# Seven half-block products for eight in the gate and value layers of a two-MLP kernel

**Profiler page.** How to read it: one execution, slowest core, us unless ns; L and a number is a source line. 1 busy time by engine, 2 the same in 40 slices (tenths; PEclk the granted TensorE clock), 3 DMA queues, 4 the chain that set the end, 5 groups by cost and what they waited for, 6 DMA issues and landing times.

```text
span 1225.0 us, 15738 instructions
## 1 busy us (share of the span) xinstructions
PE 1202.2 (98%) x6624; PEld 984.7 (80%) x6624; DVE 436.7 (36%) x652; ACT 407.6 (33%) x666; POOL 61.4 (5%) x44
## 2 busy tenths in 40 slices
PE   5899999999999999999999999999999999999998
PEld 4688888888888888888888888888888888888887
DVE  5445443353344343334443223232223223222222
ACT  3555443443353353355552121122112112112111
POOL 5455000000000000000000000000000000000000
PEclk9999999999999999999999999999999999999999
DMA  7343111121121111212231010001001001000000
GB/s 238 98 136 117 69 36 48 35 91 35 35 82 56 36 70 48 61 69 96 94 118 46 1 69 1 1 5 65 1 1 69 1 1 69 1 1 35 1 1 35
DMA packets 24980, 63.33 MB, mean 52 GB/s; under 512 B 2768, under 2 KB 3152, under 8 KB 23376
## 3 DMA queue, kind: packets, MB, share of 16 engines
q1 hardware_dynamic: 21408, 50.80, 13.1%
q10 hardware_dynamic: 3504, 11.54, 2.4%
HBM read 49.74 MB, written 12.58 MB: 51 GB/s over the span
## 4 chain that ended last, share of the span: by engine, by line
PE 96%; ACT 1%; POOL 1%; DVE 1%; DMA 1%; issue 0%; SPq 0%; DVEq 0%; ACTq 0%
PE ps L370 18%; PE ps L372 18%; PE ps L371 18%; PE ps L395 8%; PE ps L396 7%; PE ps L397 7%; PE ps L431 5%; PE ps L432 5%; PE ps L430 5%; PE ps L363 2%; PE ps L351 2%; PE ps L338 2%; DMA first_k<-k_t 0%; POOL w_lo L298 0%; ACT pt_sb L494 0%; POOL y_sb L311 0%
## 5 line engine op out<-in xcount | busy, mean ns | idle before, releaser
L370 PE MATMUL ps<-x_hi,w_hi 128*128 128x512 f32 x888 | 349.5, 394 | 1.7 <-DVE x_lo L659 1.7
L372 PE MATMUL ps<-x_hi,w_lo 128*128 128x512 f32 x888 | 346.8, 391 | 0.0
L371 PE MATMUL ps<-x_lo,w_hi 128*128 128x512 f32 x888 | 346.5, 390 | 0.0
L370 PEld LDWEIGHTS ps<-x_hi,w_hi 128*128 128x128 f32 x888 | 167.1, 188 | 36.7 <-issue 2.0
L372 PEld LDWEIGHTS ps<-x_hi,w_lo 128*128 128x128 f32 x888 | 167.2, 188 | 35.5
L371 PEld LDWEIGHTS ps<-x_lo,w_hi 128*128 128x128 f32 x888 | 167.2, 188 | 34.0
L395 PE MATMUL ps<-hid_hi,w_hi 128*128 128x512 f32 x384 | 153.7, 400 | 1.8 <-DVE hid_lo L683 1.8
L396 PE MATMUL ps<-hid_lo,w_hi 128*128 128x512 f32 x384 | 150.1, 391 | 0.0
L397 PE MATMUL ps<-hid_hi,w_lo 128*128 128x512 f32 x384 | 149.7, 390 | 0.0
L720 DVE TENSOR_TENSOR hid<-ps,act_a 128x512 f32<-128x512 f32 x72 | 49.8, 692 | 264.0 <-ACT act_a L576 263.9
L576 ACT ACTIVATE act_a<-ps 128x512 f32<-128x512 f32 x72 | 43.0, 597 | 242.6 <-PE ps L372 242.6
(11 more groups left out here) (75 smaller groups left out, 1025.1 us busy)
## 6 DMA issues: line engine op xcount, KB each, us to landing
stage<-w SPq DMA_DIRECT2D x68, 256.0 KB, 2.7
k_sb<-k_t SPq DMA_DIRECT2D x20, 384.0 KB, 3.3
v_sb<-v_t SPq DMA_DIRECT2D x20, 384.0 KB, 3.5
x_scratch<-y_sb ACTq DMA_DIRECT2D x6, 1024.0 KB, 3.8
x_raw<-x_scratch SPq DMA_DIRECT2D x6, 1024.0 KB, 4.8
q_sb<-q_t SPq DMA_DIRECT2D x20, 256.0 KB, 2.7
out<-y_sb ACTq DMA_DIRECT2D x5, 1024.0 KB, 4.4
first_k<-k_t SPq DMA_DIRECT2D x4, 384.0 KB, 5.6
```

The source lines that it names most:

```text
L370: nc.tensor.matmul(bank, hi, x_hi[:, k, :], start=(k == 0), stop=False)
L371: nc.tensor.matmul(bank, hi, x_lo[:, k, :], start=False, stop=False)
L372: return nc.tensor.matmul(bank, lo, x_hi[:, k, :], start=False, stop=(k == DK - 1))
```

**Old kernel.**

| | us |
|---|---|
| median of 3 runs (lowest to highest) | 1227.18 (1226.72 to 1227.31) |
| the profiled execution | 1226.77 |
| its span in the profile | 1225.0 |
| TensorE matmuls busy | 1202.2 (98%), 6,624 of them |
| VectorE busy | 436.7 (36%) |
| ScalarE busy | 407.6 (33%) |
| GpSimd busy | 61.4 (5%) |

**Task.**

```python
def _moe_ref(x, w_in, w_out, s, b):             # 512 -> 2048 -> 512
    h = x @ w_in
    r = np.maximum(h, 0.0)
    g = s * (r * r) + b
    return (g @ w_out).astype(np.float32)

def _moe2_ref(x, w_gate, w_val, w_out):         # 512 -> 1536 -> 512
    g = x @ w_gate
    silu = g * (1.0 / (1.0 + np.exp(-g)))
    val = x @ w_val
    return (silu * val @ w_out).astype(np.float32)

def reference(**kwargs):
    ...
    attn_out = _attn_ref(**attn_kwargs)
    x = np.ascontiguousarray(attn_out.transpose(0, 2, 1, 3)).reshape(B * S, H * D)
    x = _moe_ref(x=x, **moe_kwargs)
    return _moe2_ref(x=x, **moe2_kwargs)
```

**Patch.** The second MLP takes blocks in pairs (0 with 3, 1 with 4, 2 with 5), three passes, and hidden tiles in pairs, six steps to a pass. A step's gate product is a matrix of two blocks by two tiles, with the 512 input features in two halves, so it is a 2 x 2 by 2 x 2 product of half blocks; it is computed by seven products (Strassen's scheme in Winograd's form) where eight stood, and the value product likewise. The sums of inputs and of weights that this takes are made by GpSimd, the sums of products partly by accumulation in PSUM and partly by VectorE. The weights are no longer kept split for the whole stage: each step reads its weights from DRAM and forms the sums and both parts anew, gate (half 0) and value (half 1) each 7 x 256 columns and output weights 1,024. Output products of a step go to a rotating PSUM bank and are added to a sum in SBUF by VectorE, and the finished sums are stored by the SyncE queue. During the last block of the first MLP the first step's gate weights and the first pair's input parts are prepared. The old functions of the second MLP, the DVE weight splits and the memory layout that held all weights are gone. Allocations, semaphores, loop of loads and the removed lines are left out below; "coming" marks the last step of a pass, "held" the first step of the next.

```diff
+W_PART = {1: 0, 2: 1, 4: 2, 5: 3, 6: 4, 7: 5, 3: 6}
+PASSES = NB // 2
+NP2 = NF2 // 2
+NSTEP = PASSES * NP2
+NY = 2 * NT
+KP = 2 * P
+STEP = [(0, 1), (0, 6), "y", (0, 2), (0, 7), "y", (0, 5), (0, 4), "y", (0, 3), (1, 1), "y", (1, 6), (1, 2), "y",
+        (1, 7), (1, 5), "y", (1, 4), (1, 3), "y", "y"]
...
+        in_ps = [[ps[:, i, :] for i in banks] for banks in ((4, 5, 6, 7), (5, 4, 6, 7))]
+        out_ps = [ps[:, i, :] for i in range(4)]
         mask_in_sem = [sem(f"mask_in_sem{i}") for i in range(2)]
...
+            def load_stage2(n, which):
+                if n:
+                    if which < 2:
+                        sp.wait_ge(wp_ready[which], 2 * n)
+                    else:
+                        sp.wait_ge(wo_ready, n)
+                sp.dma_start(stage2[:, which, :], w2[n % NP2, which]).then_inc(stage2_in[which], 16)
+            def load_x2(j):
+                if j:
+                    sp.wait_ge(xp_ready, part_count(j - 1, ORDER[-1]))
+                sp.wait_ge(stored, 16 * (j + PASSES + 1) + 16)
+                for side in range(2):
+                    sp.dma_start(x_in[:, side:4:2, :, :].rearrange("p a k t -> p a (k t)"),
+                                 x2[j + side * PASSES].rearrange("p (a c) -> p a c", a=2)).then_inc(x_in_sem, 16)
+            def store_out(j, i):
+                sp.wait_ge(out_added, NY * (NP2 * j + NP2 - 1) + i + 1)
+                sp.dma_start(out_v[j + i // NT * PASSES, i % NT], acc[:, i // NT, i % NT, :]).then_inc(out_stored, 16)
...
+            def weight_sums(n, half):
+                pool.wait_ge(stage2_in[half], 16 * (n + 1))
+                if n or half:
+                    pool.wait_ge(wp_ready[1 - half], 2 * n + 2 if half else 2 * n)
+                nc.gpsimd.tensor_tensor(s_of_part(0), part(half, 3), part(half, 2), ALU.add).then_inc(s_ready[half], 1)
+                nc.gpsimd.tensor_tensor(s_of_part(2), part(half, 0), part(half, 3),
+                                        ALU.subtract).then_inc(s_ready[half], 1)
+                pool.wait_ge(s_ready[half], 4 * n + 1)
+                nc.gpsimd.tensor_tensor(s_of_part(1), s_of_part(0), part(half, 0),
+                                        ALU.subtract).then_inc(s_ready[half], 1)
+                pool.wait_ge(s_ready[half], 4 * n + 3)
+                nc.gpsimd.tensor_tensor(s_of_part(3), part(half, 1), s_of_part(1),
+                                        ALU.subtract).then_inc(s_ready[half], 1)
+            def weight_lows(n, half):
+                pool.wait_ge(wp_hi_ready[half], 2 * n + 1)
+                nc.gpsimd.tensor_tensor(wp_lo[half][:, 0:3 * KP], part(half, 0, 3),
+                                        wp_hi[half][:, 0:3 * KP].bitcast(F32), ALU.subtract).then_inc(wp_ready[half], 1)
+                pool.wait_ge(wp_hi_ready[half], 2 * n + 2)
+                nc.gpsimd.tensor_tensor(wp_lo[half][:, 3 * KP:], s_of_part(0, 4),
+                                        wp_hi[half][:, 3 * KP:].bitcast(F32), ALU.subtract).then_inc(wp_ready[half], 1)
+            def out_weight_low(n):
+                pool.wait_ge(wo_hi_ready, n + 1)
+                nc.gpsimd.tensor_tensor(wo_lo[:, n % 2, :, :].rearrange("p f d -> p (f d)"), stage2[:, 2, :],
+                                        wo_hi[:, n % 2, :, :].rearrange("p f d -> p (f d)").bitcast(F32),
+                                        ALU.subtract).then_inc(wo_ready, 1)
+            def gate_product(n, at, tile, sig):
+                pool.wait_ge(sig_ready, 4 * n + at + 1)
+                nc.gpsimd.tensor_tensor(sg[:, sig, :], c_of[0][:, tile, :], sg[:, sig, :],
+                                        ALU.mult).then_inc(t_ready, 1)
+            def x_part_sum(to, first, second, op):
+                nc.gpsimd.tensor_tensor(to, first, second, op).then_inc(xt_ready, 1)
+            def early_x_sums(j):
+                pool.wait_ge(x_in_sem, 32 * (j + 1))
+                x_part_sum(x_part[7], x_part[3], x_part[7], ALU.subtract)
+                pool.wait_ge(xt_ready, 4 * j + 1)
+                x_part_sum(x_part[6], x_part[7], x_part[1], ALU.add)
+            def late_x_sums(j):
+                pool.wait_ge(xt_ready, 4 * j + 2)
+                pool.wait_ge(xp_ready, part_count(j, 1))
+                x_part_sum(x_part[5], x_part[3], x_part[6], ALU.subtract)
+                pool.wait_ge(xp_ready, part_count(j, 2))
+                x_part_sum(x_part[4], x_part[2], x_part[6], ALU.subtract)
+            weight_sums(0, 0)
+            weight_lows(0, 0)
+            early_x_sums(0)
+            late_x_sums(0)
+            for n in range(NSTEP):
+                j, step = n // NP2, n % NP2
+                weight_sums(n, 1)
+                weight_lows(n, 1)
+                if n + 1 < NSTEP:
+                    weight_sums(n + 1, 0)
+                gate_product(n, 1, 1, 3)
+                gate_product(n, 2, 2, 2)
+                gate_product(n, 3, 0, 1)
+                if n + 1 < NSTEP:
+                    weight_lows(n + 1, 0)
+                out_weight_low(n)
+                if step == NP2 - 2 and j + 1 < PASSES:
+                    early_x_sums(j + 1)
+                if step == NP2 - 1 and j + 1 < PASSES:
+                    late_x_sums(j + 1)
...
-            def out_add(t, f):
-                pe.wait_ge(m_split, NF2 * t + f + 1)
...
+            def in_product(n, half, q):
+                j, step = n // NP2, n % NP2
+                bank = in_ps[half][{1: 0, 2: 0, 6: 1, 7: 2, 4: 2, 5: 3, 3: 3}[q]]
+                pe.wait_ge(wp_ready[half], 2 * n + (1 if W_PART[q] < 3 else 2))
+                if step == 0 and half == 0:
+                    pe.wait_ge(xp_ready, part_count(j, q))
+                if q == 2:
+                    pe.wait_ge(p1_taken, 2 * n + half + 1)
+                elif q in (4, 3):
+                    pe.wait_ge(in_taken, taken_count(n, half, {4: "U3", 3: "C22"}[q]))
+                elif n or half:
+                    before = (n, 0) if half else (n - 1, 1)
+                    pe.wait_ge(in_taken, taken_count(*before, {1: "U2", 6: "C11", 7: "C21", 5: "C12"}[q]))
+                elif q == 1:
+                    pe.wait_ge(relu_ready, NF1 * NB)
+                at = W_PART[q] * KP
+                for k in range(2):
+                    hi, lo = (w[half][:, at + k * P:at + (k + 1) * P] for w in (wp_hi, wp_lo))
+                    nc.tensor.matmul(bank, hi, xp_hi[q][:, k, :], start=(k == 0 and q not in (2, 4, 3)), stop=False,
+                                     skip_group_check=True)
+                    nc.tensor.matmul(bank, hi, xp_lo[q][:, k, :], start=False, stop=False, skip_group_check=True)
+                    last = nc.tensor.matmul(bank, lo, xp_hi[q][:, k, :], start=False, stop=(k == 1),
+                                            skip_group_check=True)
+                last.then_inc(in_ready, 1)
+            def out_product(n, i):
+                side, tile, at = i // NT, i % NT, NY * n + i
+                pe.wait_ge(m_split, 4 * n + (3 if side == 0 else 4))
+                pe.wait_ge(wo_ready, n + 1)
+                if at < 4:
+                    pe.wait_ge(y_free, DK * (NB + 1))
+                else:
+                    pe.wait_ge(out_added, at - 3)
+                bank = out_ps[at % 4]
+                for ff in range(2):
+                    hi, lo = (m[:, n % 2, side, ff, tile * P:(tile + 1) * P] for m in (m_hi, m_lo))
+                    nc.tensor.matmul(bank, hi, wo_hi[:, n % 2, ff, :], start=(ff == 0), stop=False)
+                    nc.tensor.matmul(bank, hi, wo_lo[:, n % 2, ff, :], start=False, stop=False)
+                    last = nc.tensor.matmul(bank, lo, wo_hi[:, n % 2, ff, :], start=False, stop=(ff == 1))
+                last.then_inc(out_ready, 1)
...
+            for n in range(NSTEP):
+                i = 0
+                for what in STEP:
+                    if what != "y":
+                        in_product(n, *what)
+                    elif n:
+                        out_product(n - 1, i)
+                        i += 1
+            for i in range(NY):
+                out_product(NSTEP - 1, i)
...
+            def weight_highs(n, half):
+                act.wait_ge(stage2_in[half], 16 * (n + 1))
+                if n:
+                    act.wait_ge(in_ready, in_count(n - 1, half, ORDER[-1]))
+                nc.scalar.copy(wp_hi[half][:, 0:3 * KP], stage2[:, half, 0:3 * KP]).then_inc(wp_hi_ready[half], 1)
+                act.wait_ge(s_ready[half], 4 * n + 4)
+                nc.scalar.copy(wp_hi[half][:, 3 * KP:], s_part[:, :]).then_inc(wp_hi_ready[half], 1)
+            def out_weight_high(n):
+                act.wait_ge(stage2_in[2], 16 * (n + 1))
+                if n >= 2:
+                    act.wait_ge(out_ready, NY * (n - 1))
+                nc.scalar.copy(wo_hi[:, n % 2, :, :].rearrange("p f d -> p (f d)"), stage2[:, 2, :]).then_inc(wo_hi_ready, 1)
+            def x_high(j, q):
+                if j:
```

(206 more changed lines are left out.)

264 lines of the change are left out of this document (110 added, 154 removed).

**Outcome.** Faster: a run takes 1.2% less time than it did.

The changed kernel takes 1211.55 us in the median of four runs (1211.49 to 1213.96), against 1227.24 us before: a ratio of 0.9877, interval 0.9862 to 0.9892. It is 15.7 us faster, where 39 us were forecast. The profiled execution took 1213.96 us, with a span of 1212.1 us.

The account below looks back on a forecast made before the run. It took TensorE's matmul count to bound the second MLP: 1227.2 us less 48.8 for 216 matmuls gives 1178.4, plus 10 given back makes 1188 us, range 1179 to 1206, with chance 0.95 of faster.

Parts of the forecast that it names:

- the price of the matmuls: Second MLP, TensorE-bound: 216 fewer matmuls at 0.226 us each save 48.8 us.
- ordinary steps: Second MLP: VectorE's 22.5 us, GpSimd's 25.1 and ScalarE's about 11 fit in TensorE's 29.8 us step.
- The 1 us set aside for short waits: Second MLP: about 1 us lost where an accumulation briefly waits for the copy of its first product.
- The strongest rival: Second MLP: GpSimd at 2.11 us per 512 elements paces all 18 steps, near 1270 us; slower overall given 0.04.
- the 10 us given back: Second MLP: about 3 us for first step, 6 for changes of pass, 1 for short waits, added to 1178.4 us.
- The term for the start of the stage: First step of the second MLP: about 3 us lost, with no output products to hide the splits behind.
- the term for the two changes of pass: Two changes of pass: about 2 us each and more in the steps beside them, 6 us in all.
- the forecast's 1178.4 us of matmuls: Whole kernel: 1227.2 us less 48.8 us for removed matmuls, if nothing new stalls TensorE.
- seven low parts of 1,024 columns: Changes of pass: seven splits of 1,024 elements come on top of VectorE's 22.5 us a step.
- VectorE beside GpSimd: Second MLP: seven VectorE operations a step with two SBUF inputs take 1.24 us beside working GpSimd, instead of 0.69.

**Why the direction was right and the size wrong.**

**What was right: the price of the matmuls.** The forecast took TensorE as the bound and 216 matmuls at 0.226 us, 48.8 us. The traces show starts 0.2267 us apart before and after the change, and in 500 us of ordinary steps, with the renewal of the input parts left out, TensorE stood for 0.02 us. The saving in matmuls was 49.0 us.

**What was right: ordinary steps.** The forecast argued that 22.5 us of VectorE, 25 us of GpSimd and 11 us of ScalarE fit in a step of 29.8 us. In the 100 us from 680 to 780 us VectorE was busy 72 us, GpSimd 74 us and ScalarE 34 us, and TensorE all 100. The 1 us set aside for short waits there was not needed. The strongest rival, that GpSimd would set the pace of all steps and end near 1270 us, did not come: its operations of 1,024 columns took 2.4 us, under twice the 1.57 us median of the 512-column ones that it was sized from.

**What failed: the 10 us given back.** The measured time is 1211.55 us against 1227.24 before, ratio 0.9877 [0.9862, 0.9892], and the forecast was 1188 with a top of 1206. The term for the start of the stage was 3 us and measured 11.6; the term for the two changes of pass, where the input parts are made anew for the next pair of blocks, was 6 us and measured 24.4 by the intervals between matmuls (12.8 and 11.6). With the measured 36.3 us in place of 10, less 1.9 us of slack that the stage had before and with 1.3 us more ahead of it, the forecast's 1178.4 us of matmuls become 1214 us, which is the profiled execution (1213.96). With the input parts not renewed at the changes the kernel took 1189.0 us, so the renewal cost 22.6 us by the medians and 24.8 between the profiled executions, about two thirds of the 36 us. That is the main cause. The entry is the other third, by the trace of that same run, which still shows 11.6 us there; no run removed the work of the entry by itself.

**Why it was so much: queues, not loads.** The forecast compared busy sums per step and let the extra work of a change mostly hide. It counted seven low parts of 1,024 columns for VectorE; for GpSimd's four sums of input halves (2.4 to 2.9 us each) and ScalarE's seven casts (1.04 us each), which a change brings as well, it had no term. Even so no engine was full: in the 54 us around the first change VectorE was busy 42.6 us, GpSimd 42.1 and ScalarE 21.6. What the trace shows there is a chain through three queues: VectorE's low part of one input part; GpSimd's last sum of halves, during which VectorE's value product stands; that hidden tile's high and low parts; ScalarE's three input casts and two weight casts, with 1.0 us of waiting for GpSimd's weight sums; and only then the ScalarE copy of the first gate product, for which TensorE waits. At the first change it waited 2.95 us for the low part of the hidden tile and 3.85 us for that copy, at the second 2.94 and 2.71. Three runs shorten one link each: with the copy put ahead of the two weight casts the kernel took 1202.8 us, with VectorE's low parts at the changes cut to 8 columns 1204.0 us, with GpSimd's sums there cut to 8 columns 1202.0 us. Each gains 8 to 10 us, none what leaving the renewal out gains, and in the latter two the wait on the copy stays at 2.9 us at both changes, where the timeline shows ScalarE's own five casts, 4.8 us without a gap, ahead of it. How far the three add up was not tried.

**At the entry** TensorE waited 4.4 us for the same copy. By the trace the last GpSimd sum began only when VectorE had made the third low part, which stood behind the last tile of the first MLP, 16.5 us after GpSimd had come free, and the last two input casts, four result copies and two weight casts of ScalarE followed it. With the copy ahead of the weight casts that wait was 2.0 us. The rest of the entry's 11.6 us was not taken apart by a run.

**VectorE beside GpSimd: right in the sum, too low for a single operation.** The forecast gave an operation with two SBUF inputs 1.24 us from rows where GpSimd's operations were 512 wide. Here they are up to 1,024 wide and take 2.4 us. The three value products of a step took 0.95 us in the mean, three of its low parts 1.40 and the fourth 2.21, together 9.3 us where the forecast had 8.7, so the sum of a step was not what failed. But a single one took up to 2.67 us, and at a change of pass one such operation stands in the chain. With GpSimd's operations cut to 256 columns the low parts took 0.97 and 0.72 us, so the time is set by when the other engine's operation ends. The Trainium skill, "SBUF — State Buffer", section "Who interferes with whom", states this as a rule: a VectorE instruction with two SBUF inputs and a GpSimd instruction that reads SBUF exclude one another, and the second to issue stands until the first is through. The trace agrees: a value product begun at 818.54 us beside a GpSimd sum that ran from 817.98 to 820.35 ended at 820.90, after 2.36 us instead of 0.69.

**The clock took nearly a fifth of it.** Around the waits at the entry (4.4 us) and at each change (2.9 us, then 3.9 or 2.7) the granted clock was 0.5, the lower level of 1.2 GHz, and 34 intervals between matmuls were 0.43 us instead of 0.2267: 6.8 us of the 36. With the copy moved ahead of the weight casts 7 such intervals were left in the whole stage. The Trainium skill, "TensorE: Matmul & The Clock Gate", section "What's actually happening", says that an idle array falls to 1.2 GHz; by that rule a wait costs more than its own length, and the trace agrees with these 6.8 us.

**The net.** With one of the seven products made twice, so with the old number of matmuls, the kernel took 1251.75 us, 24.7 us over the kernel before, though about 9 us of the waits are hidden by the longer steps. The new arrangement by itself loses; the missing eighth product pays for it and leaves 15.7 us.

**What to carry to other kernels.**

When work is moved to other engines, fitting it in by busy time per step holds for steady steps only; price each irregular place (entry, change of pass) by walking the chain through the engines' queues from the last input to the operation that TensorE waits for, and put the operation that frees its PSUM bank ahead of whatever waits for another engine. Where VectorE reads two SBUF operands beside GpSimd, take the length of GpSimd's operations as its possible delay, but cutting them short can cost more on GpSimd than it gives on VectorE. Test the total by leaving the irregular work out: one such run separates it from the pace of the steady steps.

**What the runs showed of the hardware.**

That GpSimd loses as well as VectorE when its operations are cut was not expected. A 256-column low part of the output weights took 0.97 us in the mean, 3.9 us for four, against 2.41 us for the same 1,024 columns in one operation, while VectorE's operation beside it went from 2.21 to 0.72 us; the kernel went from 1211.6 to 1224.7 us.

The delay goes both ways. A GpSimd sum of 256 columns took 0.73 us where no VectorE operation with two SBUF inputs ran. At the first change of pass, beside such operations, the four weight sums took 1.18, 1.25, 1.71 and 1.65 us; with VectorE's low parts of the input cut to 8 columns the last two took 0.74 and 0.73 us.
